# P times V in two column halves of the array, inside an attention and two-layer feed-forward kernel

**Trace summary.** One profiled execution on the slowest core, in us unless ns is written; L12 is line 12 of the kernel. 1 busy time (PEld: TensorE's weight loads), 2 busy tenths in 40 slices (PEclk: granted clock), 3 DMA queues, 4 the chain that ended last, 5 costly groups with the idle time before them and its releaser, 6 DMA issues.

```text
span 1105.9 us, 21270 instructions
## 1 busy us (share of the span) xinstructions
PE 1090.4 (99%) x7584; PEld 1010.5 (91%) x7584; DVE 618.8 (56%) x1383; ACT 559.8 (51%) x1025; POOL 446.5 (40%) x390
## 2 busy tenths in 40 slices
PE   5999999999999999999999999999999999999998
PEld 5999999999999989988899888998889988998887
DVE  6899999999973434533533645743533542543311
ACT  6888888888873433533434444532432432433322
POOL 3666666665643345335244354321222212212122
PEclk9999999999999999999999999999999999999999
DMA  6555655555467686687597598774564565465261
GB/s 184 200 179 158 204 169 190 178 167 188 154 222 269 258 308 243 218 324 257 187 336 255 194 367 283 260 277 155 200 229 181 189 223 198 163 228 192 88 223 59
DMA packets 81999, 236.61 MB, mean 214 GB/s; under 512 B 7424, under 2 KB 11520, under 8 KB 79872
## 3 DMA queue, kind: packets, MB, share of 16 engines
q1 hardware_dynamic: 81920, 235.56, 60.8%
HBM read 187.83 MB, written 47.71 MB: 213 GB/s over the span
## 4 chain that ended last, share of the span: by engine, by line
PE 98%; DVE 0%; SPq 0%; DMA 0%; issue 0%; ACT 0%; DVEq 0%; ACTq 0%
PE h_ps L719 29%; PE y_ps L769 18%; PE y_ps L773 18%; PE turned L685 10%; PE scores L671 8%; PE turned L652 6%; PE h_ps L746 4%; PE turned L680 2%; PE turned L688 2%; PE turned L645 1%; PE turned L656 1%; DMA consts<-tau_dram 0%; SPq L370 0%; SPq L366 0%; DVE probs L1071 0%; PE turned L654 0%
## 5 line engine op out<-in xcount | busy, mean ns | idle before, releaser
L620 POOL TENSOR_TENSOR g_lo<-g,g_hi 128x512 fp32r<-128x512 f32 (+1 forms) x160 | 186.8, 1189 | 509.8 <-ACT g_hi L983 509.8
L719 PEld LDWEIGHTS h_ps<-x_ops,slot 128*128 128x128 f32 x2688 | 338.9, 191 | 11.5
L719 PE MATMUL h_ps<-x_ops,slot 128*128 128x256 f32 x2688 | 342.1, 282 | 0.0
L1071 DVE SCALAR_TENSOR_TENSOR probs<-probs,thresh,expo 128x576 f32<-128x576 f32 x144 | 147.1, 1022 | 9.0 <-ACT expo L871 1.7
L871 ACT ACTIVATE expo<-probs,neg_max 128x576 f32<-128x576 f32 x144 | 111.8, 776 | 36.0 <-DVE probs L1071 28.5
L685 PE MATMUL turned<-v_nat,probsT 128*128 128x65 f32 x1024 | 128.7, 269 | 0.0
L685 PEld LDWEIGHTS turned<-v_nat,probsT 128*128 128x128 f32 x1024 | 124.4, 192 | 0.2
L769 PE MATMUL y_ps<-g_hi,wout_hi 128*128 128x512 f32 (+1 forms) x320 | 119.3, 373 | 0.0
L769 PE MATMUL y_ps<-g_hi,wout_lo 128*128 128x512 f32 (+1 forms) x320 | 119.2, 373 | 0.0
L769 PE MATMUL y_ps<-g_lo,wout_hi 128*128 128x512 f32 (+1 forms) x320 | 118.9, 372 | 0.0
L1132 DVE TENSOR_TENSOR u<-h_ps,c 128x256 f32<-128x256 f32 x64 | 27.2, 425 | 162.5 <-PE h_ps L719 156.5
(11 more groups left out here) (101 smaller groups left out, 1661.9 us busy)
## 6 DMA issues: line engine op xcount, KB each, us to landing
slot<-ws SPq DMA_DIRECT2D x80, 1024.0 KB, 5.3
slot<-ws SPq DMA_DIRECT2D x64, 768.0 KB, 7.1
ws<-slot SPq DMA_DIRECT2D x16, 1024.0 KB, 4.7
ws<-prep SPq DMA_DIRECT2D x16, 1024.0 KB, 9.8
v_nat<-v_dram SPq DMA_DIRECT2D x16, 520.0 KB, 3.7
w_block<-w_in_dram SPq DMA_DIRECT2D x32, 256.0 KB, 4.9
wout_raw<-w_out_dram SPq DMA_DIRECT2D x32, 256.0 KB, 4.4
q_raw<-qT_dram SPq DMA_DIRECT2D x32, 144.0 KB, 4.1
```

Of the source, the lines that this page charges most:

```text
L620: pool.tensor_tensor(g_lo[:, q % 2, fi, 0:width], g[:, fi, 0:width], g_hi[:, q % 2, fi, 0:width].bitcast(F32), ALU.subtract).then_inc(g_lo ...
L719: last = pe.matmul(h_ps[:, bank, 0:HALF_T], slot[:, q % 3, wp, a, kb * P:(kb + 1) * P], x_ops[:, b, xp, kb * HALF_T:(kb + 1) * HALF_T], st ...
L1071: dve.scalar_tensor_tensor(p, p, thresh[:, side:side + 1], expo[:], ALU.is_le, ALU.mult).then_inc(masked, 1)
```

**Timings so far.**

| | before |
|---|---|
| median of the runs | 1107.55 us |
| the profiled execution's own time | 1107.74 us |
| its span | 1105.9 us |
| PE / PE weight load busy | 1090.4 / 1010.5 us |
| VectorE / ScalarE / GpSimd busy | 618.8 / 559.8 / 446.5 us |
| share of PE in the chain that ended last | 98% |
| granted TensorE clock | 1.00 |
| PE instructions in P times V: one head's plain blocks, L685 | 1024 |
| shared last block, L688 | 128 |
| TAIL_UNIT, L680 | 160 |

**Computes.**

```python
def _attn_ref(q, k, v, tau):                      # 4 x 8 heads, 576 tokens, 64 wide
    scale = 1.0 / np.sqrt(q.shape[-1])
    scores = scale * np.matmul(q, k.transpose(0, 1, 3, 2))
    thresh = np.max(scores, axis=-1, keepdims=True) - tau
    scores = np.where(scores >= thresh, scores, -1000000000.0)
    scores = scores - np.max(scores, axis=-1, keepdims=True)
    attn = np.exp(scores)
    attn = attn / (np.sum(attn, axis=-1, keepdims=True) + 1e-09)
    return np.matmul(attn, v).astype(np.float32)
...
    x = attn_out.transpose(0, 2, 1, 3) as [2304, 512]
    h = x @ w_in;  x = (h * clip(h + 3, 0, 6) / 6) @ w_out          # w_in [512, 2048]
    h = x @ w2_in; return (h - np.tanh(h)) @ w2_out                 # the same shapes
```

**Patch.** Each matmul of times_v is replaced by two, for queries 0 to 63 and 64 to 127. Each has 64 stationary columns, is placed at array column 0 or 64 and writes the 64 PSUM partitions of its queries. The moving operand is the same for both. In the plain units it is as wide as before (65 columns, and 130 in the shared last block); in TAIL_UNIT each half takes the 65 columns of its own head instead of the 130 of both.

```diff
             def times_v(w, side, par):
                 rows = lambda j: probsT[:, side, j * P:(j + 1) * P]
-                if w == TAIL_UNIT:
-                    for j in range(QB):
-                        values = v_nat[:, par, 0:VPLAIN].rearrange("p (a c) -> p a c", a=2)[:, :, j * OW:(j + 1) * OW]
-                        last = pe.matmul(out_ps, rows(j), values, start=(j == 0), stop=(j == QB - 1))
-                else:
-                    head = w % 2
-                    for j in range(QB - 1):
-                        at = head * VPLAIN + j * OW
-                        last = pe.matmul(out_ps[:, head * OW:(head + 1) * OW], rows(j), v_nat[:, par, at:at + OW],
-                                         start=(j == 0 and head == 0), stop=False, skip_group_check=True)
-                    if head:
-                        last = pe.matmul(out_ps, rows(QB - 1), v_nat[:, par, VBOTH:VBOTH + 2 * OW],
-                                         start=False, stop=True, skip_group_check=True)
+                for turn in range(QB if w == TAIL_UNIT or w % 2 else QB - 1):
+                    for side_of in range(2):
+                        queries = slice(side_of * TAIL, (side_of + 1) * TAIL)
+                        if w == TAIL_UNIT:
+                            at, width, to = (side_of * QB + turn) * OW, OW, side_of * OW
+                            first, end = turn == 0, turn == QB - 1
+                        elif turn < QB - 1:
+                            at, width, to = w % 2 * VPLAIN + turn * OW, OW, w % 2 * OW
+                            first, end = turn == 0 and w % 2 == 0, False
+                        else:
+                            at, width, to = VBOTH, 2 * OW, 0
+                            first, end = False, True
+                        last = pe.matmul(out_ps[queries, to:to + width], rows(turn)[:, queries],
+                                         v_nat[:, par, at:at + width], start=first, stop=end,
+                                         tile_position=(0, side_of * TAIL), skip_group_check=True)
                 last.then_inc(o_ready, 1)
```

**Estimate beforehand.** The prediction took attention to be bound by TensorE, with VectorE next. It summed 1107.5 + 6 (shared last block) + 29 (borders) = 1142.5 us and predicted 1142 us, range 1104 to 1180.

**Effect.** The edit hardly moved the run time (-0.38%).

| | before | after |
|---|---|---|
| median of the runs | 1107.63 us | 1103.45 us (1102.78 to 1104.38) |
| ratio after / before, 95% interval | | 0.9962 (0.995 to 0.9975) |
| span of the profiled execution | 1105.9 us | 1101.7 us |
| PE / PE weight load busy | 1090.4 / 1010.5 us | 1080.1 / 955.7 us |
| share of PE in the chain that ended last | 98% | 91% |

The kernel before was run three more times, which moved its median from 1107.55 to 1107.63 us. The change made the kernel 0.4% faster. All of it is in attention: the first matmul of w_out comes 4.24 us earlier, and the span is 4.2 us shorter.

The account below looks back on a forecast made before the run.

Parts of the forecast that it names:

- TensorE bounds attention: Attention, 100 to 200 us: TensorE busy throughout, VectorE next at 93.99 us; shortening TensorE's queue brings at most 6%, about 20 us.
- the load of 128 stationary columns sets the pace of P times V: P times V: instructions start about 105 ns apart at 65 or 130 streamed columns; at 65 the load, not streaming, sets this.
- two halves take 53 ns each: P times V: two half loads at about 53 ns give 105 again, so nothing is won in L685 or the tail unit.
- the shared last block: 64 odd units: 130 columns streamed twice, two more instructions at 100 ns, up to 13 us without overlap; 6 us taken.
- each border: Each of 144 units goes to half-array work and back, 288 changes; estimated 100 ns each, 29 us in all.
- The upper bound: At the borders: a change that lets the array empty costs up to 164 ns, 47 us in all.
- The way to the other side: P times V: changes cost nothing, halves also load side by side until VectorE binds; near 1092 us; chance of faster 0.15.
- The likeliest case: Whole kernel: slower by over 0.2%, at 1142 us, with 6 us for the last block and 29 for borders; chance 0.75.

**Why the prediction was wrong: halves that load side by side, and VectorE behind them.**

The main cause of the 4.2 us (1107.63 to 1103.45 us): two column halves of the array load and stream side by side, which took some 64 us out of P times V on TensorE's queue. Going over to halves and back took 45 to 48 us of that. What was left, 16 to 19 us by this sum, measured 14.2 us when VectorE's mask was halved in both kernels (1104.38 to 1090.16 us). With the whole mask VectorE, and what hangs on it, let only 4.2 of it come through.

- **That TensorE bounds attention, and VectorE comes close behind** held. With VectorE's mask halved, the unchanged kernel gained only 3.3 us, and the changed one 13.3 us.
- **That the load of 128 stationary columns sets the pace of P times V, at 105 ns, and not the streaming of 65 columns** held in kind. From load to load the trace has 112 ns rather than 105, for 65 moving columns and for 130. Inside one half, with the same 65 moving columns and half the stationary ones, the distance was 57 ns. With 130 moving columns in halves it no longer held: there pairs of halves came 115 ns apart, so the moving columns set the pace.
- **That two halves take 53 ns each, so that nothing is won "even if the halves stream side by side"** is the step that failed. One half does take about that, 57 ns, but the prediction let the loads of the two halves follow one another. With the halves in turn, the load of the second started 7 ns behind that of the first, and a pair came every 58 ns. When the same instructions were put in a row, half by half, the kernel took 1138.44 us; that order alone cost 35 us. The gain by these distances: 1184 plain whole-array instructions at 112 ns became as many pairs at 58 ns, 64 us less. The Trainium skill, TensorEngine Tiling (Array Packing), Key Properties, says that different tiles can load weights and multiply in parallel; the runs agree. The Trainium skill, TensorE: Matmul & The Clock Gate, The mechanism, says that a load overlaps with matmuls in flight only when its row group differs. Here all instructions use the same rows. Yet on the whole array 130 moving columns took no longer per instruction than 65, so the streaming was hidden behind the loads, and the halves ran side by side; here the measurement decides.
- **That the shared last block, streamed twice at 130 columns, adds 6 us** missed: it added nothing. An odd unit, which has this block, took 0.23 us longer than an even one before and 0.22 us after.
- **That each border costs an estimated 100 ns, 29 us in all** had the right mechanism and too small a size. With one turn of each unit in halves the kernel took 1138.64 us, 31 us more than before, although that turn itself saves some 14 us: 45 us for the borders, or 48 us when measured from the kernel before with VectorE's mask halved, 0.31 to 0.34 us for the two borders of a unit. The upper bound that the prediction gave, 164 ns a border or 47 us, lies in that range. It came from a matmul's 269 ns less the distance of 105, and no run shows that the cost consists of that.
- **The way to the other side that the prediction named**, halves that also load side by side until VectorE binds, is half of what happened. It was told with borders that cost nothing and ended near 1092 us, and the chance of a faster kernel was 0.15. The likeliest case had the borders, and summed their cost without the gain. The range ended at 1104, 0.55 us above the result; no case joined the gain with the cost.

**What to carry to other kernels.**

Two column halves of the array pay only when neighbouring instructions alternate between them, and each stretch of half-array work pays for two borders, here 0.31 to 0.34 us. A stretch must save more than that. Here a whole-array instruction in two halves saved 54 ns, so by these numbers, as an estimate, about six of them pay for the borders; the stretches of eight gained 0.10 us. Before a load is summed as a fixed price per column, ask whether the loads of two parts can overlap. When the engine that binds has a neighbour at 94%, put the gain through the neighbour too: 14 us off TensorE's queue were worth 4.

**What the runs showed of the hardware.**

Changing between whole-array and half-array matmuls leaves a gap of 0.17 us in front of the first load of the halves, in all four kernels with such borders, whether four or sixteen instructions follow; the same gap stands in front of the scores behind an odd unit in the changed kernel (41 times from 100 to 300 us). The two borders together cost 0.31 to 0.34 us by the time of the kernel.

Instructions of 64 stationary and 65 moving columns came every 57 ns within one half. With alternating halves a pair came every 58 ns, its two instructions 7 ns apart. With 130 moving columns such pairs came 115 ns apart. With 128 stationary columns an instruction came every 112 ns, for 65 moving columns as for 130.

VectorE's mask of 128x576, the same work in each kernel, lasted 1022 ns on average before, 1052 ns after and 909 and 910 ns in the two kernels whose TensorE was 31 us slower. In the changed kernel the 30 ns more than before are, in 144 units, 4.3 us more work on the engine that holds it back. What makes the mask faster or slower was not tried.
